# Turning queries and keys in 32x32 squares on VectorE, and one softmax half a slot earlier

**Trace summary.** One profiled execution on the slowest core, in us unless ns is written; L12 is line 12 of the kernel. 1 busy time (PEld: TensorE's weight loads), 2 busy tenths in 40 slices (PEclk: granted clock), 3 DMA queues, 4 the chain that ended last, 5 costly groups with the idle time before them and its releaser, 6 DMA issues.

```text
span 979.2 us, 19296 instructions
## 1 busy us (share of the span) xinstructions
PE 949.6 (97%) x6991; PEld 901.4 (92%) x6991; DVE 719.9 (74%) x1147; ACT 493.3 (50%) x1023; POOL 276.1 (28%) x299
## 2 busy tenths in 40 slices
PE   8889999999999999999999899999999999999998
PEld 7888999998999999999999899997999998999997
DVE  5887776675865767757647877888977898876665
ACT  6666544444445445444455566445556445544441
POOL 3666310001300012000033745246353264323300
PEclk9999999999999999999999999999999999999999
DMA  8931311103201023120022142222522221422201
GB/s 171 263 106 41 99 38 26 44 10 90 76 20 50 13 51 85 38 57 8 14 98 60 48 148 65 65 65 65 173 86 65 74 80 52 144 81 86 67 22 65
DMA packets 126033, 71.27 MB, mean 73 GB/s; under 512 B 61668, under 2 KB 115448, under 8 KB 125944
## 3 DMA queue, kind: packets, MB, share of 16 engines
q1 hardware_dynamic: 121800, 69.02, 24.6%
q10 hardware_dynamic: 4144, 1.03, 0.7%
HBM read 60.60 MB, written 9.44 MB: 72 GB/s over the span
## 4 chain that ended last, share of the span: by engine, by line
PE 81%; DVE 9%; issue 4%; ACT 3%; DMA 1%; POOL 1%; SPq 0%; DVEq 0%; ACTq 0%
PE banks L1506 23%; PE banks L1453 18%; PE banks L1439 17%; PE banks L1563 14%; PE banks L1420 2%; DVE pos L1140 2%; PE banks L1404 2%; PE banks L1396 1%; PE banks L1382 1%; PE banks L1391 1%; PE banks L1408 1%; PE banks L1425 1%; DVE tops_front L1175 1%; DVE g1lo L1147 1%; PE banks L1533 1%
## 5 line engine op out<-in xcount | busy, mean ns | idle before, releaser
L1563 PE MATMUL banks<-wo,g 128*128 128x512 f32 x648 | 156.3, 393 | 3.4 <-DVE yacc L1234 3.4
L1506 PE MATMUL banks<-tops_front,wst 128*128 128x384 f32 x864 | 153.7, 335 | 1.4 <-ACT snap L901 1.4
L1506 PEld LDWEIGHTS banks<-tops_front,wst 128*128 128x128 f32 x864 | 149.9, 188 | 2.3 <-ACT snap L901 2.3
L1563 PEld LDWEIGHTS banks<-wo,g 128*128 128x128 f32 x648 | 120.2, 188 | 30.4 <-DVE yacc L1234 7.0
L1453 PE MATMUL banks<-g1hi,W_front 128*128 128x288 f32 x640 | 145.1, 303 | 0.0
L1439 PE MATMUL banks<-xhi,W_front 128*128 128x288 f32 x640 | 142.8, 300 | 0.0
L1140 DVE SCALAR_TENSOR_TENSOR pos<-neg,coef,pos 128x288 f32<-128x288 f32 x128 | 79.5, 621 | 83.9 <-ACT neg L841 83.8
L1506 PE MATMUL banks<-tops_back,wst 128*128 128x384 f32 x648 | 118.8, 336 | 0.0
L1506 PEld LDWEIGHTS banks<-tops_back,wst 128*128 128x128 f32 x648 | 114.0, 188 | 2.8
L840 ACT ACTIVATE pos<-banks 128x288 f32<-128x288 f32 x128 | 52.2, 408 | 127.0 <-PE banks L1439 126.7
L1453 PEld LDWEIGHTS banks<-g1hi,W_front 128*128 128x128 f32 x640 | 106.8, 188 | 2.3 <-issue 0.2
(11 more groups left out here) (158 smaller groups left out, 1887.7 us busy)
## 6 DMA issues: line engine op xcount, KB each, us to landing
wst_raw<-in_moe_w_gate_dram SPq DMA_DIRECT2D x36, 256.0 KB, 3.4
wst_raw<-in_moe_w_val_dram SPq DMA_DIRECT2D x36, 256.0 KB, 4.3
wo_raw<-in_moe_w_out_dram SPq DMA_DIRECT2D x36, 256.0 KB, 4.6
x_scratch<-xbuf SPq DMA_DIRECT2D x8, 576.0 KB, 3.7
xn<-x_scratch SPq DMA_DIRECT2D x3, 1536.0 KB, 7.2
out_dram<-yacc SPq DMA_DIRECT2D x18, 256.0 KB, 2.0
vwin<-in_v_dram SPq DMA_DIRECT2D x90, 51.0 KB
W_raw<-in_moe_w_in_dram SPq DMA_DIRECT2D x16, 256.0 KB, 5.8
```

The costliest lines, as they stand in the source:

```text
L1506: last = pe.matmul(bank[:, 0:TH], w, x, start=starts and t + j == 0, stop=(t == 1 and j == 2), skip_group_check=not starts)
L1563: last = pe.matmul(y_b[r % 2][:, :], g, wo[n % 2][:, c, w, :], start=(c == 0 and j == 0), stop=(c == 1 and j == 2))
```

**Old kernel.**

| what | before |
|---|---|
| median of 3 runs (lowest to highest) | 982.47 us (982.14 to 985.79) |
| the profiled execution, its span | 981.07 us, 979.2 us |
| granted TensorE clock | 1.00 |
| busy: PE, PEld, DVE, ACT, POOL | 949.6, 901.4, 719.9, 493.3, 276.1 us |
| 300 to 363 us of the span (63 us), attention of a second half: PE, DVE, ACT busy | 63.00, 42.26, 29.32 us |
| 363 to 427 us (64 us), attention of a first half: PE, DVE, ACT busy | 62.71, 44.97, 30.70 us |
| 555 to 979 us (424 us), the second MLP: PE, DVE busy | 416.20, 333.44 us |
| DMA packets, and those under 512 B | 126033, 61668 |
| keys, from issue to landing, min/median/max | 2.3/2.8/3.6 us |

**Computes.**

```python
def sm_attn(qq, kk, vv):
    s = scale * np.matmul(qq, kk.transpose(0, 1, 3, 2))
    s = s - np.max(s, axis=-1, keepdims=True)
    a = np.exp(s)
    a = a / (np.sum(a, axis=-1, keepdims=True) + 1e-09)
    return np.matmul(a, vv)
out_d = sm_attn(q_d, k_d, v_d)                 # means of 4 positions, repeated 4 times
mask = np.abs(pos[:, None] - pos[None, :]) < factor
scores = scale * np.matmul(q, k.transpose(0, 1, 3, 2))
scores = np.where(mask, scores, -1000000000.0)
...
out_local = np.matmul(attn, v)
return (out_up + out_local).astype(np.float32)
# first MLP
h = x @ w_in
g = np.maximum(h, 0.0) + alpha * np.minimum(h, 0.0)
return (g @ w_out).astype(np.float32)
# second MLP
xn = x / rms * rms_g
return (silu(xn @ w_gate) * (xn @ w_val) @ w_out)
```

**Patch.** In all units but those of the very first half, queries and keys are no longer turned by TensorE and copied by ScalarE. DMAs bring them in so that each 32x32 square stands where its turned square belongs (in runs of 128 bytes, where there were 256), and one VectorE instruction turns all squares of a tile in place of step A: T for the keys of a pair (128x576, once in a batch), Q for the queries of a unit (128x288). T and Q of the pairs 1 to 3 stand one and two slots behind the scores of the pair before; those of pair 0 stand in slots 27 and 29 of the half before. The query's scale moves into the exponentials. F stands four slots behind B, not five.

```diff
-    FILLS = (3, 1)
+    FILLS, SQ = 3, 32
...
     FIRST_DVE = "A0 A1 B0 A2 B1 F0 A3 B2 B3 F1 D0 F2 F3 X0 L0 D1 L2 X1 D2 D3 X2 X3 L4"
 
     SLOT_OF_B = (3, 9, 15, 21)
-    SLOTS_AFTER_B = {"B": (0,), "P": (2,), "E": (2,), "F": (5,), "C": (8,)}
+    SLOTS_AFTER_B = {"B": (0,), "P": (2,), "E": (2,), "F": (4,), "C": (8,)}
     SLOT_OF_D = (25, 25, 31, 31)
     PT = 3
-    SLOTS_OF_A = ((0, 0, 1), (6, 6, 7), (12, 12, 13), (18, 18, 19)), ((0,), (6,), (12,), (18,))
-    IN_SLOT = "BDCAFPE"
+
+    SLOT_OF_T, SLOT_OF_Q = (27, 4, 10, 16), (29, 5, 11, 17)
+    IN_SLOT = "BDCTQFPE"
...
         xbuf = sb("xbuf", [P, KT, TB1], f32, part1)
         ident = sb("ident", [P, P], f32, part1)
         mask = sb("mask", [QW, 2, LOCAL], f32, part1)
-        q_tok = sb("q_tok", [PR, 2, 3, 2, D], f32, part1)
-        k_tok = sb("k_tok", [PR, 6, 2, D], f32, part1)
+        q_sq = sb("q_sq", [P, 2, HALF], f32, part1)
+        k_sq = sb("k_sq", [P, S], f32, part1)
         qT = sb("qT", [P, 2, HALF], f32, part1)
         kT = sb("kT", [P, G, S], f32, part1)
         qd = sb("qd", [P, 2, QW], f32, part1)
...
         FILLING, WIDE = "ABCD", "BC"
 
         def parts_of(h, kind):
-            return FILLS[h] if kind == "A" else 1
+            return FILLS if kind == "A" else 1
 
         def in_banks(order, ring):
...
         steps = [{s: [] for s in range(2 * C1)} for h in range(2)]
+        ahead = [{s: [] for s in range(2 * C1)} for h in range(2)]
         for h in range(2):
             for kind in IN_SLOT:
                 for p in range(G):
-                    at = (SLOTS_OF_A[h][p] if kind == "A" else SLOT_OF_D[p:p + 1] if kind == "D"
-                          else [SLOT_OF_B[p] + s for s in SLOTS_AFTER_B[kind]])
+                    if kind in "TQ":
+                        if kind == "Q" or h == 0:
+                            (steps if p else ahead)[h][(SLOT_OF_T if kind == "T" else SLOT_OF_Q)[p]].append((kind, p, 0))
+                        continue
+                    at = SLOT_OF_D[p:p + 1] if kind == "D" else [SLOT_OF_B[p] + s for s in SLOTS_AFTER_B[kind]]
                     for j, slot in enumerate(at):
                         steps[h][slot].append((kind, p, j))
         bank_of = [in_banks([step for s in range(2 * C1) for step in steps[h][s]], [6, 7]) for h in range(2)]
...
         def step_count(b, h, kind, p, j):
 
-            if kind == "A":
-                return sum(FILLS) * G * b + (FILLS[0] * p + j if h == 0 else FILLS[0] * G + FILLS[1] * p + j) + 1
-            return unit(b, h, p) + 1
+            return (FILLS * p + j if kind == "A" else unit(b, h, p)) + 1
 
         def filled(eng, b, h, kind, p, j=0):
...
         def load_k(eng, b, p, heads=(0, 1)):
 
             n0 = H * b + 2 * p
-            first = is_first(b, 0)
-            dst, sem_in = (k_tok_first[:, p], s_k_first[p]) if first else (k_tok[:, :], s_k_in)
-            if not first:
-                eng.wait_ge(s_filled["A"], step_count(b, 0, "A", p - 1, 2) if p else sum(FILLS) * G * (b - 1) + FILLS[0] * G)
-            for e in heads:
-                eng.dma_start(dst[:, :, e, :], kf[bass.ds(n0 + e, 1), :, :]
-                              .rearrange("n (r p) d -> p (n r) d", r=6)).then_inc(sem_in, 16)
+            if is_first(b, 0):
+                for e in heads:
+                    eng.dma_start(k_tok_first[:, p, :, e, :], kf[bass.ds(n0 + e, 1), :, :]
+                                  .rearrange("n (r p) d -> p (n r) d", r=6)).then_inc(s_k_first[p], 16)
+            else:
+                eng.wait_ge(s_kt, G * b + p - G + BEGUN)
+                for e in heads:
+                    load_squares(eng, k_sq[:, :], e, kf[bass.ds(n0 + e, 1), :, :], s_k_in)
+
+        def load_squares(eng, dst, e, src, sem_in):
+
+            for j in range(D // SQ):
+                at = D * e + SQ * j
+                eng.dma_start(dst[at:at + SQ, :].rearrange("p (k c) -> p k c", c=SQ),
+                              src[:, :, SQ * j:SQ * j + SQ].rearrange("n (k r) c -> r (n k) c", r=SQ)
+                              ).then_inc(sem_in, 16)
 
 
         BEGUN = 16
-        begun = [s_xlo, s_neg, s_g, s_glo, s_g_used, s_h, s_acc_act, s_acc_dve, s_x2_out]
+        begun = [s_kt, s_xlo, s_neg, s_g, s_glo, s_g_used, s_h, s_acc_act, s_acc_dve, s_x2_out]
 
         block = ctx.enter_context(nc.Block())
...
             def load_q(b, h, p):
 
                 n0 = H * b + 2 * p
-                first = is_first(b, h)
-                dst, sem_in = (q_tok_first[:, p], s_q_first[p]) if first else (q_tok[:, p % 2], s_q_in[p % 2])
-                if not first and not (isinstance(b, int) and b == 0 and p < 2):
-
-                    filled(sp, *((b, h, "A", p - 2) if p >= 2 else (b, 0, "A", p + 2) if h else (b - 1, 1, "A", p + 2)))
+                if not is_first(b, h) and not (isinstance(b, int) and b == 0 and p < 2):
+                    sp.wait_ge(s_qt, unit(b, h, p) - G - 1)
                 for e in range(2):
-                    sp.dma_start(dst[:, :, e, :], qf[bass.ds(n0 + e, 1), h * HALF:(h + 1) * HALF, :]
-                                 .rearrange("n (r p) d -> p (n r) d", r=3)).then_inc(sem_in, 16)
+                    src = qf[bass.ds(n0 + e, 1), h * HALF:(h + 1) * HALF, :]
+                    if is_first(b, h):
+                        sp.dma_start(q_tok_first[:, p, :, e, :], src.rearrange("n (r p) d -> p (n r) d", r=3)
+                                     ).then_inc(s_q_first[p], 16)
+                    else:
+                        load_squares(sp, q_sq[:, p % 2, :], e, src, s_q_in[p % 2])
 
             def load_v4(b, p):
...
             def after_step(b, h, kind, p, j, more):
 
-                if kind == "A" and j == 0:
+                if kind == "Q":
                     if p + 2 < G:
                         load_q(b, h, p + 2)
                     elif h == 0:
                         load_q(b, 1, p + 2 - G)
                     elif more:
                         load_q(b + 1, 0, p + 2 - G)
-                if kind == "A" and j == 2 and p + 1 < G:
-                    load_k(sp, b, p + 1)
-                    load_v4(b, p + 1)
+                if kind == "T":
+                    if p + 1 < G:
+                        load_k(sp, b, p + 1)
+                        load_v4(b, p + 1)
+                    elif more:
+                        load_k(sp, b + 1, 0)
                 if kind == "D":
                     if p + 2 < G:
                         load_v(b, h, p + 2)
...
                     elif more:
                         load_v(b + 1, 0, p + 2 - G)
 
-            def block1(b, half, group, more=True, pieces=False):
+            def block1(b, half, group, then=None, more=True, pieces=False):
 
                 for s in range(2 * C1):
                     if s == 4 and not (isinstance(b, int) and b == 0 and half == 0):
                         store_block1(*((b, 0) if half else (b - 1, 1)))
-                    if group is not None:
-                        for step in steps[group[1]][s]:
-                            after_step(*group, *step, more)
-                        if group[1] == 1 and s == 2 * C1 - 4 and more:
-                            load_k(sp, group[0] + 1, 0)
-                            load_v4(group[0] + 1, 0)
+                    if pieces and s == 0:
+                        after_step(*group, "Q", 0, 0, more)
+                        load_k(sp, 1, 0)
+                    for step in steps[group[1]][s]:
+                        after_step(*group, *step, more)
+                    if group[1] == 1 and s == SLOT_OF_T[0] and more:
+                        load_v4(group[0] + 1, 0)
+                    if then is not None:
+                        for step in ahead[then[1]][s]:
+                            after_step(*then, *step, more)
                     if pieces:
                         for n in range(W_FRONT + 2 * s, W_FRONT + 2 * s + 2):
                             if n < Q1:
...
             for n in (14, 11, 13, 15, 16, 17, 18, 19):
                 load_piece(n)
 
-            block1(0, 0, (0, 1), pieces=True)
+            block1(0, 0, (0, 1), (1, 0), pieces=True)
             with sp.Fori(0, B - 2) as b:
-                block1(b, 1, (b + 1, 0))
-                block1(b + 1, 0, (b + 1, 1))
-            block1(B - 2, 1, (B - 1, 0))
+                block1(b, 1, (b + 1, 0), (b + 1, 1))
+                block1(b + 1, 0, (b + 1, 1), (b + 2, 0))
+            block1(B - 2, 1, (B - 1, 0), (B - 1, 1), more=False)
             block1(B - 1, 0, (B - 1, 1), more=False)
             load_block2(0)
             store_block1(B - 1, 0)
...
                     if j == 0:
                         later(act, s_filled["B"], n - 1)
-                    if j == 1 and not is_first(b, h):
-                        act.wait_ge(s_filled["B"], n - G + 1)
                     filled(act, b, h, kind, p, j)
                     dst = qT[:, p % 2, :] if j == 0 else kT[:, p, (j - 1) * HALF:j * HALF]
```

(61 more changed lines are left out.)

**Estimate beforehand.** The prediction took TensorE to bound the stretch the change touches, busy practically all the time from 300 to 427 us. Its terms summed as 982.5 - 15.8 - 4.5 + 2.8 = 965 us, between 959 and 974 us.

**Outcome.** New time over old: 0.9838, so faster.

| | before | after |
|---|---|---|
| median of 6 runs (lowest to highest) | 982.89 us (979.41 to 987.37) | 966.31 us (965.43 to 969.37) |
| ratio, 95% interval | | 0.9838 (0.9819 to 0.9857) |
| the profiled execution, its span | 981.07 us, 979.2 us | 966.67 us, 964.9 us |
| granted TensorE clock in it | 1.00 | 0.996 |

The account below looks back on a forecast made before the run.

Parts of the forecast that it names:

- TensorE's own time: Turns removed from TensorE's chain: twelve units lose nine (10.2 us), sixteen lose three (at most 5.6 us), together 15.8 us off.
- Waits that go away: TensorE's waits for sums of queries (2.0 us), ahead of turns (1.3 us), most of 1.4 us for VectorE: up to 4.5 us.
- issue: TensorE's wait ahead of the turns, 1.3 us, expected to go with turning done a whole step ahead.
- VectorE's 22 us of turns: 28 turns at 0.45 and 12 at 0.75 us added to VectorE; late low parts behind the scores give back 2 to 3 us.
- The earlier softmax: Softmax's second half earlier: takes most of the 1.4 us that turns of the probabilities waited for VectorE.
- The strongest way to the other side: Turns at four times a reduction's duration make VectorE the bound in first halves, near 988 us; slower by over 0.5%: 0.06.
- Loads in smaller runs: Key loads have about five slots to land and took 2.8 us; smaller packets may double that without harm.

**Why the prediction was right.**

The main cause first: TensorE bounds the stretch where attention runs beside the first MLP, and it no longer turns queries and keys. With just as many turns put back on it, which nothing waits for, the kernel took 976.4 us, 10 us of the 16.6 us that the change brings. The forecast was 965 us, the kernel takes 966.3 us (before 982.9, ratio 0.984), and the main mechanism is the one that was named. That the total came so close is partly luck: the forecast took off 15.8 and 4.5 us and added 2.8 us for VectorE, and the first and the last of these were both too large. Its terms came out like this.

- **TensorE's own time, forecast 15.8 us.** It is about 10 us: 976.4 against 966.3 us in the medians, and in the profiles six of the halves of the first MLP became 10.5 us longer with the turns put back. The term was too large, first, because three turns in the chain were taken at 0.35 us, where the same three stand at 0.25 us elsewhere. Nine together took 0.75 us, not 0.85, which makes the term 13.0 us. Second, not all of that comes off the end, since TensorE arrives earlier and then waits for VectorE ahead of the turns of the probabilities, 1.1 us in all; with the turns put back it doesn't.
- **Waits that go away, forecast up to 4.5 us.** The sum was about right. With the turns put back, the three halves of the MLP that carry a first half's attention were still 4.7 us shorter than in the kernel before, and 5.2 us shorter than in the kernel before with only the softmax moved. That is the round trip at TensorE's turns, ScalarE's copies and VectorE's sums, among it the 2.0 us of waits for the sums of queries. The wait called "issue" (1.3 us), which was counted in, stayed at 1.6 us: it moved to the next instruction behind the loop's end.
- **VectorE's 22 us of turns, forecast to give back 2 to 3 us.** They give back nothing that shows: with the turns cut to 32 columns, which leaves out 14 of the 22 us, the kernel took 966.4 us, the same as with whole ones.
- **The earlier softmax, priced at a part of 1.4 us.** This was the worst reading. Moved alone in the kernel before, it brought nothing (983.4 us, ratio 1.0016). Taken out of the change, it cost 7 us in the medians (973.4 us), 5.2 us in the profiled first halves and nothing in the second halves. In first halves VectorE has to empty the next scores in time for TensorE's turns of the probabilities, and TensorE now comes there earlier: from one pair's scores to the next it takes 11.5 us where it took 12.3 us. VectorE's sum of work is not the reason: with its turns cut short and the late place the first halves were still 64.8 to 66.4 us, against 62.6 to 65.1. What the waits have in common is GpSimd. At the late place the last product of the softmax and the chunk's sum, which stand right ahead of the next maxima, meet GpSimd's sums of values, and both take 0.99 us instead of 0.45 and 0.51. That happened five times in the three first halves, and at these five places, and nowhere else, TensorE waited for VectorE to empty the scores (6.5 us in all). Where the sum of values began after the pair, the pair took its usual time and TensorE didn't wait. So it is the place together with GpSimd's sums that counts. That is read from one profile and borne out by that of the late place with short turns (six and six), but no run moved the sums. Nor was it tested that the waits need the earlier arrival of TensorE; that the kernel with the turns put back has none of them fits it.
- **The strongest way to the other side, priced at 988 us.** The condition didn't hold, since a turn costs as much as a reduction (0.77 against 0.75 us, 0.47 against 0.45). But the price was wrong: with each turn done four times the kernel took 1010.5 us, and with each done twice 983.4 us, as much as before the change. The forecast divided VectorE's busy time by a half's length (50 of 62 us). What counts is the stretch from one pair's scores to the next. In the tightest one of a first half VectorE is now busy for 11.3 of 11.65 us, up from 10.0 of 13.0, and in the next for 10.3 of 11.5, up from 9.1 of 12.3. A part of these two times is TensorE's clock, which was at 1.2 GHz for 3.4 us in two of the first halves with twice the turns and for 10.2 and 6.8 us in two with four times.
- **Loads in smaller runs, forecast harmless.** They are: in runs of 64 bytes instead of 128 the kernel took 966.9 us.

What stays open is the spread between executions, 965 to 969 us. In the profiles of the changed kernel and of most of its variants TensorE's clock falls to 1.2 GHz for 3.4 to 13.7 us at a time in the first 90 us. The profile of the kernel before has no such stretch, though some of its executions have a mean clock below 1 as well. Fillers in TensorE's wait ahead of the first MLP (965.9 us against 967.1 us) did not tell it apart. Of the 17 us that the doubled turns cost in the medians, the profiled execution, with a mean clock of 0.993, shows 14.3 us by its span, 9.7 us of it in the six halves. At most 3.4 us of these 9.7 are the low clock. Whether the doubled turns also bring on the low clock, by making TensorE wait, is open.

**What to carry to other kernels.**

When work moves from the engine that bounds to one with room, measure the room over the repeating step in which the work lands, not over the stage: VectorE was 78% busy over a first half, but 97% in the tightest step from scores to scores, and the same amount of work once more was no longer free. Compare a step with the same step of the kernel before. On an engine that works in program order, a place just ahead of what the bounding engine waits for is dear: here the same instructions one slot earlier were worth 5 to 7 us with this change and nothing without it. Look also at what a third engine runs at that moment, since here the cost came where GpSimd's sums met them. Price each part of a change in the kernel in which the other part is present.

**What the runs showed of the hardware.**

- VectorE turns 128x576 4-byte elements in 32x32 squares in 768 ns and 128x288 in 470 ns, against 753 and 453 ns for a reduction over the same tile.
- TensorE turns a 96x128 tile in about 83 ns when nine stand in a row (0.75 us for nine), though each record says 244 to 248 ns, since they overlap; the length in the chain is the price.
- While GpSimd added tiles of 72x256, VectorE's product of 96x288 elements took 0.99 us instead of 0.45 and its three-operand sum of 128x288 took 0.99 instead of 0.51. VectorE's reduction of 96x288 from PSUM beside such an addition took its usual 0.45 us.
- Doubling the number of DMA packets for queries and keys (62,471 more) changed the time by less than 0.1%, though the packets' share of the 16 engines' time rose from 26.7% to 29.3%.
- TensorE's clock can stand at 1.2 GHz for 13.7 us in a row (29.3 to 43.0 us) in one execution, which took 971.6 us; the five others of the same kernel, at mean clocks of 0.998 and 1.00 instead of 0.991, had 965.3 to 967.5.
